# Experts ordered by tile count from a table made on the chip, with register-addressed weights

**Trace summary.** How to read it: one execution, slowest core, us unless ns; L and a number is a source line. 1 busy time by engine, 2 the same in 40 slices (tenths; PEclk the granted TensorE clock), 3 DMA queues, 4 the chain that set the end, 5 groups by cost and what they waited for, 6 DMA issues and landing times. The chain is left out here.

```text
span 1364.4 us, 23781 instructions
## 1 busy us (share of the span) xinstructions
PE 1295.2 (95%) x7590; PEld 1139.6 (84%) x7591; DVE 883.3 (65%) x1733; ACT 712.7 (52%) x1391; POOL 415.4 (30%) x323
## 2 busy tenths in 40 slices
PE   5999999999999999899999999999839999999996
PEld 4888888888888888798989898989638888888885
DVE  6888888888888888764656565656476615533251
ACT  5888888888888887643222222222335425342241
POOL 3444444444444410022222222222243313222131
PEclk9999999999999999899999999999959999999998
DMA  6133332222232210453010101000156614423110
GB/s 198 52 90 90 89 89 89 89 89 89 89 89 89 89 55 19 162 166 108 1 47 0 46 0 46 0 24 1 41 192 253 198 70 154 161 69 135 41 32 27
DMA packets 65697, 114.76 MB, mean 84 GB/s; under 512 B 5392, under 2 KB 31136, under 8 KB 65650
## 3 DMA queue, kind: packets, MB, share of 16 engines
q1 hardware_dynamic: 61138, 101.84, 23.3%
q0 software_dynamic: 4512, 12.33, 2.9%
HBM read 89.41 MB, written 16.61 MB: 78 GB/s over the span
## 5 line engine op out<-in xcount | busy, mean ns | idle before, releaser
L446 DVE TENSOR_TENSOR pT_l<-tp,pT_h 128x512 fp32r<-128x512 f32 (+1 forms) x432 | 229.4, 553 | 57.5 <-ACT pT_h L360 52.5
L360 ACT ACTIVATE pT_h<-tp 128x512 fp32r<-128x512 f32 (+1 forms) x432 | 205.0, 495 | 89.1 <-PE tp L578 84.6
L578 PE MATMUL tp<-ident,prob 128*128 128x128 f32 x1296 | 208.2, 280 | 4.3 <-DVE pT_l L446 1.6
L790 ACT ACTIVATE ex<-hid 128x384 f32<-128x384 f32 x96 | 47.2, 492 | 281.1 <-PE hid L880 281.1
L757 POOL TENSOR_TENSOR g_l<-g_f,g_h 128x384 fp32r<-128x384 f32 x96 | 98.4, 1025 | 302.1 <-ACT g_h L770 302.1
L541 PE MATMUL sc<-kT,qT 128*128 128x512 f32 (+1 forms) x480 | 178.2, 373 | 11.2 <-ACT prob L398 10.1
L452 DVE TENSOR_REDUCE own_max<-sc 128x1 f32<-128x1024 f32 x144 | 175.0, 1215 | 11.0 <-PE sc L541 11.0
L398 ACT ACTIVATE prob<-sc,neg_max 128x1152 f32<-128x1152 f32 x144 | 176.1, 1223 | 3.7 <-DVE negated L487 3.7
L564 PE MATMUL out_ps<-pT_h,v_hl 128*128 128x256 f32 (+1 forms) x576 | 171.7, 314 | 1.2 <-DVE x_raw L462 1.1
L541 PE MATMUL sc<-kT,qTs 128*128 128x512 f32 (+1 forms) x480 | 170.0, 356 | 0.0
L564 PE MATMUL out_ps<-pT_l,v_hl 128*128 128x256 f32 (+1 forms) x576 | 161.5, 297 | 0.0
(11 more groups left out here) (202 smaller groups left out, 2735.2 us busy)
## 6 DMA issues: line engine op xcount, KB each, us to landing
we_raw<-in_moe_w_dram SPq DMA_DIRECT2D x64, 512.0 KB, 4.3
qTs<-qT SPq DMA_DIRECT2D x32, 320.0 KB, 4.0
stage_k<-in_k_dram SPq DMA_DIRECT2D x16, 576.0 KB, 4.1
stage_q<-in_q_dram SPq DMA_DIRECT2D x16, 576.0 KB, 5.7
v_raw<-in_v_dram SPq DMA_DIRECT2D x16, 576.0 KB, 6.7
inv_bc<-rs_dram SPq DMA_DIRECT2D x32, 144.0 KB, 3.0
xT_dram<-x_out SPq DMA_DIRECT2D x16, 288.0 KB, 2.2
x_f<-xT_dram SPq DMA_DIRECT2D x6, 768.0 KB, 5.0
```

What stands on the lines that cost most here:

```text
L360: nc.scalar.activation(pT_h[:, j:j + n, at:at + P], bank(odd, r)[:, 0:n * P].rearrange("p (j n) -> p j n", n=P), ACT.Copy).then_inc(high_d ...
L446: nc.vector.tensor_tensor(pT_l[:, j:j + n, at:at + P], bank(odd, r)[:, 0:n * P].rearrange("p (j n) -> p j n", n=P), pT_h[:, j:j + n, at:at ...
L578: last = nc.tensor.transpose(bank(buf, r)[:, n * P:(n + 1) * P], prob[buf][:, j * P:(j + 1) * P], ident[:, :])
L790: nc.scalar.activation(ex[:, fc % RING, :], hid[fc % RING][:, 0:N], ACT.Exp).then_inc(ex_ready, 1)
```

**Starting point.**

| what | before |
|---|---|
| time, median of 3 runs | 1367.4 us |
| span of the profiled execution | 1364.4 us |
| PE busy | 1295.2 us (95%) |
| DVE busy | 883.3 us (65%) |
| ACT busy | 712.7 us (52%) |
| POOL busy | 415.4 us (30%) |
| experts' first up projection starts | 1017.28 us |
| ReLU operations in the trace, two per tile | 54 |

**Computes.**

```python
logits = xn @ en.T / tau
expert_idx = np.argmax(logits, axis=1)
...
gate_w = probs[np.arange(N), expert_idx]
out = np.zeros((N, D), dtype=np.float32)
for e in range(E):
    mask = expert_idx == e
    if not mask.any():
        continue
    h = np.maximum(x[mask] @ w1[e], 0.0)
    out[mask] = gate_w[mask, None] * (h @ w2[e])
```

**Modification.** The table now holds, in the order of the tile counts (largest first, ties by number), each slot's first tile and its expert, then the number of experts with two tiles or more (LARGE) and the last slot (LAST). An expert without tokens gets no tile, and one tile is enough. The loop over slots is one loop for experts of two tiles or more and one for the single-tile slots that remain. The buffer of the split weights is an offset in a register. Every slot's first tile splits the weights of the next slot; after the last slot the chunks are released without a load. The weights are loaded by an expert index from the table, the first ones too, and no longer wait for the first gather.

```diff
-MIN_TILES = 2
+SLOTS = 9
+FIRST, EXPERT, LARGE, LAST, TABLE = 0, SLOTS + 1, 2 * SLOTS + 1, 2 * SLOTS + 2, 2 * SLOTS + 3
...
-    def load(self, sp, e):
+    def load(self, sp, e, before):
 
         for c in range(self.CHUNKS):
...
+            if before is not None:
+                self.wait_free(sp, c, before)
...
-                src, size = self.w1_v[e, :, c * n:(c + 1) * n, :], self.F
+                src, size = self.w1_v[bass.ds(e, 1), :, c * n:(c + 1) * n, :], self.F
...
+    def load_none(self, sp, before):
+
+        for c in range(self.CHUNKS):
+            self.wait_free(sp, c, before)
+            sp.nop(nofuse=True).then_inc(self.loaded[c], 16)
...
-    def up(self, w, k, n):
+    def up(self, w, off, k, n):
 
-        return w[:, k * self.F + n * 512:k * self.F + (n + 1) * 512]
+        return w[:, bass.ds(off + (k * self.F + n * 512), 512)]
 
-    def down(self, w, c):
+    def down(self, w, off, c):
 
-        return w[:, self.n + c * DM:self.n + (c + 1) * DM]
+        return w[:, bass.ds(off + (self.n + c * DM), DM)]
...
-    def sync(sp):
-        weights.load(sp, 0)
...
         link(V.tensor_reduce(tiles[:, :], more[:, :, :], AX.X, ALU.add))
-        link(V.tensor_scalar(tiles[:, :], tiles[:, :], float(MIN_TILES), None, ALU.max))
-        link(V.tensor_tensor_scan(ends[:, :], ones_e[:, :], tiles[:, :], 0.0, ALU.mult, ALU.add))
-        V.tensor_copy(table[:, 1:E + 1], ends[0:1, :])
-        link(V.tensor_tensor(starts[:, :], ends[:, :], tiles[:, :], ALU.subtract))
+        link(V.scalar_tensor_tensor(key[:, :], tiles[:, :], float(E), e_iota[:, :], ALU.mult, ALU.subtract))
+        link(V.tensor_tensor(larger[:, :, :], key[:, :].unsqueeze(1).broadcast_to([P, E, E]), key[:, :].unsqueeze(2).broadcast_to([P, E, E]), ALU.is_gt))
+        link(V.tensor_reduce(order[:, :], larger[:, :, :], AX.X, ALU.add))
...
+        V.tensor_tensor(larger_tiles[:, :, :], larger[:, :, :], tiles[:, :].unsqueeze(1).broadcast_to([P, E, E]), ALU.mult)
+        V.tensor_tensor(in_slot[:, :, :], by_expert(order, SLOTS), by_slot(SLOTS), ALU.is_equal)
+        V.tensor_tensor(earlier[:, :, :], by_expert(order, SLOTS + 1), by_slot(SLOTS + 1), ALU.is_lt)
+        link(V.tensor_scalar(two[:, :], tiles[0:1, :], 2.0, 0.0, ALU.is_ge, ALU.add, accum_out=table_f[:, LARGE:LARGE + 1]))
+        V.tensor_scalar(any_tile[:, :], tiles[0:1, :], 1.0, 0.0, ALU.is_ge, ALU.add, accum_out=table_f[:, LAST:LAST + 1])
+        V.tensor_tensor(slot_e[:, :, :], in_slot[:, :, :], by_expert(e_iota, SLOTS), ALU.mult)
+        link(V.tensor_tensor(earlier[:, :, :], earlier[:, :, :], by_expert(tiles, SLOTS + 1), ALU.mult))
+        link(V.tensor_reduce(table_f[:, EXPERT:EXPERT + SLOTS], slot_e[:, :, :], AX.X, ALU.add))
+        V.tensor_reduce(table_f[:, FIRST:FIRST + SLOTS + 1], earlier[:, :, :], AX.X, ALU.add)
+        link(V.tensor_scalar(table_f[:, EXPERT:EXPERT + SLOTS], table_f[:, EXPERT:EXPERT + SLOTS], float(E), E - 1.0, ALU.add, ALU.min))
+        link(V.scalar_tensor_tensor(table_f[:, LAST:LAST + 1], table_f[:, LAST:LAST + 1], -1.0, table_f[:, LARGE:LARGE + 1], ALU.add, ALU.max))
+        V.tensor_copy(table[:, :], table_f[:, :]).then_inc(table_ready, 1)
+
+        link(V.tensor_reduce(starts[:, :], larger_tiles[:, :, :], AX.X, ALU.add))
...
         def all_experts(eng, tile):
...
-            with eng.Fori(0, E // 2 - 1) as i:
-                for par in range(2):
-                    one(2 * i + par, par, True)
-            one(E - 2, 0, True)
-            one(E - 1, 1, False)
+            with eng.Fori(0, large) as s:
+                first = entry(eng, FIRST + s, 0, most - 2)
+                end = entry(eng, FIRST + 1 + s, 2, most)
+                off = eng.snap((s % 2) * weights.size)
+                tile(first, off, s)
+                with eng.Fori(first + 1, end) as j:
+                    tile(j, off, None)
+            with eng.Fori(large, last + 1) as s:
+                first = entry(eng, FIRST + s, 2, most - 1)
+                off = eng.snap((s % 2) * weights.size)
+                tile(first, off, s)
...
         def _(sp):
-            route_sync(sp)
-            sp.wait_ge(gathered, 16)
-            for e in range(1, E):
-                weights.load(sp, e)
+            sp.wait_ge(table_ready, 1)
+            weights.load(sp, entry(sp, EXPERT, 0, E - 1), None)
+            last = entry(sp, LAST, 1, SLOTS - 1)
+            with sp.Fori(0, last) as s:
+                weights.load(sp, entry(sp, EXPERT + 1 + s, 0, E - 1), s)
+            weights.load_none(sp, last)
...
-    SLOT_TILES = NTOK // P + MIN_TILES * (E - 1) + 2
+    SLOT_TILES = NTOK // P + (E - 1) + 1 + 2
```

More of the change, by code:

```diff
@@ L937, in __init__, with wait_free @@
         self.raw = sb("we_raw", [P, 2 * n])
-        self.high = [sb(f"we_high{i}", [P, 2 * n], F32R) for i in range(2)]
-        self.rest = [sb(f"we_rest{i}", [P, 2 * n], F32R) for i in range(2)]
-        self.n = n
+        self.high, self.rest = (sb(f"we_{x}", [P, 4 * n], F32R) for x in ("high", "rest"))
+        self.n, self.size = n, 2 * n
         self.loaded = [sem(f"we_loaded{c}") for c in range(self.CHUNKS)]
         self.rounded, self.dve_rest, self.pool_rest = (sem(s) for s in ("we_rounded", "we_dve_rest", "we_pool_rest"))
-    def load(self, sp, e):
+    def wait_free(self, sp, c, s):
+        if c in self.POOL_CHUNKS:
+            sp.wait_ge(self.pool_rest, len(self.POOL_CHUNKS) * s + self.POOL_CHUNKS.index(c) + 1)
+        else:
+            sp.wait_ge(self.dve_rest, len(self.DVE_CHUNKS) * s + self.DVE_CHUNKS.index(c) + 1)
+    def load(self, sp, e, before):
         for c in range(self.CHUNKS):
[L947 to L950, removed]
+            if before is not None:
+                self.wait_free(sp, c, before)
             at = slice(c * self.cols, (c + 1) * self.cols)
@@ L957, in load @@
                 c2 = c - self.CHUNKS // 2
[L958 to L970, removed]
-        done = self.pool_rest if c in self.POOL_CHUNKS else self.dve_rest
-        ops.tensor_tensor(self.rest[par][:, at], self.raw[:, at], self.high[par][:, at], ALU.subtract).then_inc(done, 1)
@@ L974, in wait_split @@
-    def wait_split(self, pe, e):
-        pe.wait_ge(self.dve_rest, len(self.DVE_CHUNKS) * e + len(self.DVE_CHUNKS))
-        pe.wait_ge(self.pool_rest, len(self.POOL_CHUNKS) * e + len(self.POOL_CHUNKS))
-    def up(self, w, k, n):
-        return w[:, k * self.F + n * 512:k * self.F + (n + 1) * 512]
-    def down(self, w, c):
-        return w[:, self.n + c * DM:self.n + (c + 1) * DM]
-def route(nc, sb, ps, sem, scores, y_scale, weights, ident, table, ids, gates, routed):
-    E = table.shape[1] - 1
+                src, size = self.w2_v[bass.ds(e, 1), :, c2 * n:(c2 + 1) * n, :], DM
@@ new lines, in load, with at, round @@
+            sp.dma_start(self.raw[:, at].rearrange("p (k f) -> p k f", f=size), src.rearrange("e p k f -> (e p) k f")).then_inc(self.loaded[c], 16)
+    def load_none(self, sp, before):
+        for c in range(self.CHUNKS):
+            self.wait_free(sp, c, before)
+            sp.nop(nofuse=True).then_inc(self.loaded[c], 16)
+    def at(self, off, c):
+        return bass.ds(off + c * self.cols, self.cols)
+    def round(self, act, s, off, c):
+        act.wait_ge(self.loaded[c], 16 * s + 16)
+        self.nc.scalar.activation(self.high[:, self.at(off, c)], self.raw[:, self.at(0, c)], ACT.Copy).then_inc(self.rounded, 1)
@@ new lines, in subtract, with wait_split @@
+    def subtract(self, eng, ops, s, off, c):
+        eng.wait_ge(self.rounded, self.CHUNKS * s + c + 1)
+        done = self.pool_rest if c in self.POOL_CHUNKS else self.dve_rest
+        ops.tensor_tensor(self.rest[:, self.at(off, c)], self.raw[:, self.at(0, c)], self.high[:, self.at(off, c)], ALU.subtract).then_inc(done, 1)
+    def wait_split(self, pe, s):
+        pe.wait_ge(self.dve_rest, len(self.DVE_CHUNKS) * s + len(self.DVE_CHUNKS))
+        pe.wait_ge(self.pool_rest, len(self.POOL_CHUNKS) * s + len(self.POOL_CHUNKS))
@@ L996, in route @@
+    def up(self, w, off, k, n):
+        return w[:, bass.ds(off + (k * self.F + n * 512), 512)]
+    def down(self, w, off, c):
+        return w[:, bass.ds(off + (self.n + c * DM), DM)]
+def route(nc, sb, ps, sem, scores, y_scale, weights, ident, table, ids, gates, table_ready, routed):
+    E = weights.w1_v.shape[0]
     NT = NTOK // P
@@ L1009, in route @@
     more = sb("more", [P, E, NT])
-    tiles, ends, starts, ones_e = (sb(n, [P, E]) for n in ("tiles", "ends", "starts", "ones_e"))
+    tiles, key, starts, order = (sb(n, [P, E]) for n in ("tiles", "order_key", "starts", "order"))
+    larger, larger_tiles = sb("larger", [P, E, E]), sb("larger_tiles", [P, E, E])
+    in_slot, slot_e = sb("in_slot", [1, SLOTS, E]), sb("slot_e", [1, SLOTS, E])
+    earlier = sb("earlier", [1, SLOTS + 1, E])
+    two, any_tile = sb("two_tiles", [1, E]), sb("any_tile", [1, E])
+    table_f = sb("table_f", [1, table.shape[1]])
     token_i = sb("token_i", [P, NT], I32)
@@ L1017, in route @@
```

(82 more changed lines are left out.)

**After the run.** The kernel now needs 4.6% less time.

The changed kernel takes 1303.88 us (median of 4 runs, 1302.75 to 1305.15) beside 1368.11 us for the kernel before on the same chip: ratio 0.9535, 95% interval 0.952 to 0.955. The prediction was 1305 us, between 1297 and 1325.

A forecast was written before the change was run, and what follows sets the result against it. TensorE was taken as the only limit from 1017 us to the end, its tiles gapless at 12.35 us. Sum: 1367.4 - 74.1 + 2.5 + 2 + 6 = about 1304; predicted 1305 us, between 1297 and 1325.

The forecast's parts named there:

- the six filler tiles: Tiles without tokens among the 27 that TensorE runs; removing 6 at 12.35 us each was to save 74.1 us.
- The count of tiles: Read from stores that move nothing: counts 7, 5, 5, 2, 1, 1, so 21 tiles where 27 run.
- +2.5 for the table: About 13 more small VectorE operations, 0.17 to 0.3 us each, on the path to the ids: about +2.5 us.
- +2 for the crowded gather: First weights wait for the table; their rounding and the second slot's loads crowd the first gather: about +2 us.
- The exposed splits of the next weights: Splits end some 3 us after their tile, showing before the next slot after a lone tile and at the end: +6.
- The risk that the prediction put first on the other side: Computing register addresses for 21 x 48 matmuls costs TensorE's queue 75 ns more each than hidden, eating all 74 us: 1378 us.

**Why the prediction was right in its sum, and where single steps missed.**

The main cause of the gain is the six filler tiles that TensorE no longer computes, at 12.35 us each, 74.1 us. Three things show it. The kernel before ran 27 tiles and the kernel after 21, with the step between tiles at 12.35 and 12.37 us. Six gathers and the weights of two experts are missing from the DMA queues. And with every expert put back to two tiles in the new structure, 28 tiles, the kernel took 1389.6 us: the new order, the loops and the table saved nothing without the tiles. Nor did the two experts' weight loads hold TensorE up: it waited for no weights between two tiles of the kernel before, and a step is the same with a change of the weights or without, to about 0.1 us. The register addresses alone, with the rolled loop, took 1368.4 us beside 1367.9.

The count of tiles. The prediction read it from the stores: a store with all its rows out of bounds moves nothing. It gave 7, 5, 5, 2, 1 and 1. The trace after has 21 gates, and new weights are split in its 1st, 8th, 13th, 18th, 20th and 21st tile, which are those counts. This step carried the sum: from the averages of the profile before nobody could have said whether one tile or nine would go.

The routing, forecast at +2.5 for the table and +2 for the crowded gather, took +5.1 us in the traces, from the start of the routing to the first up projection (30.9 and 36.0 us). The sum was nearly right, the parts were not; they are -0.6 at the ids, +1.1 and +3.4 at the gather and +1.2 ahead of the first matmul:

- The table's operations cost +2.2 us on VectorE, as forecast, but the ids came 0.6 us earlier after the start of the routing. The smaller slot tables took 0.7 us less, and the late load of the first weights, which now wait for the table, moved one of GpSimd's two subtractions behind the ids: two of VectorE's took 2.35 us instead of 4.52. That was luck in the timing. With every expert put back to two tiles and the same late load both of GpSimd's fell ahead of the ids, VectorE's two took 4.50 us, and the ids came 25.4 us after the start of the routing instead of 22.2; a larger slot table is a part of that.
- The gather took 7.4 us beside the second expert's loads instead of 4.0, +3.4, and was issued 1.1 us later behind GpSimd's subtraction. With the loads held until the gather had landed it took 3.5 us, and although the ids then came 2.1 us later the first projection started 3.0 us earlier. But that kernel's time was 1302.9 us beside 1303.9: in its trace 0.3 us went in the first tile and 1.3 us in the last up projection, which took 8.56 us instead of 7.30 behind the wait for the last weights.
- TensorE stood still for 1.2 us between the rounded rows (1022.83 us) and its first matmul (1024.06 us). It reads the table only behind the transposes, four entries where there were two. That is read from the code and the gap; no run took the reads away. The prediction did not have this term.

The exposed splits of the next weights, forecast at +3 before the last single-tile expert and +3 at the end, measured 3.7 and 2.8 us. The forecast read them from the store of the third tile, 4.8 us behind TensorE against 1.7 us undisturbed; the undisturbed one is 2.0 us in the trace, which makes 2.8. Without the split on the last tile the last gate started 0.7 us behind the last matmul instead of 3.2. The term that was missing is the clock: behind the 3.7 us wait TensorE was granted 0.51 of full speed, the 1.2 GHz level, and the last up projection took 7.30 us instead of 5.44, +1.9. With one tile forced on the two empty experts there were three such waits of 3.6 us and three slow projections of 7.1 to 8.4 us, and the kernel took 1340.6 us. Over all runs seven such waits stand in five traces, and the projection behind them took 7.1 to 8.6 us, 1.6 to 3.1 us too long. The Trainium skill, "TensorE: Matmul & The Clock Gate", section "Part 1: The HAM clock gate", has two levels of the clock and the lower one behind idle time; by that rule a wait is paid twice, and the trace agrees, with 0.51 behind a wait and 1.00 before it.

The account of the two spans: -74.1 for the tiles, +5.1 for the routing, -0.9 for the first tile (14.7 us instead of 15.6), +0.3 for the other steps, +3.7 and +1.9 for the last change of the expert, +2.8 for the last gate, -1.6 from the last store's issue to the end, and +1.7 because the routing itself began later, ahead of anything that the change touches. That is -61.1 us, and the spans differ by 61.2. The first tile took 14.2 to 15.7 us over the eight traces, so the 0.9 us is no more than its spread. The medians differ by 64.2 us. These 3 us come from which executions were profiled: the one after took 1304.99 us, 1.1 us over its median, and the one before, by our estimate from its span and the 1.8 us that lie between span and time after, 1366.2 us, 1.9 us below its median. The 1.6 us at the end are not explained by any run.

That the median fell within 1.1 us of the forecast is therefore partly luck. The count of the tiles and the step carried it; the clock (+1.9) and the wait ahead of the first matmul (+1.2) were missing, the ids came 3.1 us sooner than its +2.5 says, the gather cost 4.5 us instead of 2, and the end of the kernel and the spread of the executions made up for the rest.

The risk that the prediction put first on the other side, 75 ns for each register-addressed matmul, did not come: the step of 12.37 us leaves less than 1 ns for each of 48.

**What to carry to other kernels.**

Where one engine is gapless through equal pieces of work, count the pieces that do nothing; a scatter whose queue moves no bytes gives them away, and here each was worth one step of 12.35 us. Then look at the pieces that have become short: an expert with one tile cannot hide the split of the next expert's weights. With two of them at the end there was one wait, with four there were three, and with two tiles in every expert none; and each wait cost a second time in the clock. Before a load or a subtraction is moved off a chain, look at which engine it stood beside: here the late loads cost the first gather 4.5 us and gave 2.1 us back at the ids, and undoing both gained at most 1.5 us by the medians.

**What the runs showed of the hardware.**

- A matmul whose moving operand is addressed by a register costs the same here as one with a fixed address: 12.35 us for a tile of 48 in both, and 309.30 beside 308.93 us for 25 steps.
- Behind a wait of 3.6 us TensorE ran at the lower level of its clock. In the changed kernel it was granted 1.00 during the wait, 0.51 for the first 2.6 us behind it, and 1.00 again from 1282.0 us on. Seven such waits in five kernels cost 1.6 to 3.1 us each, so the cost of the same wait varies by about as much as some of the effects measured here.
- VectorE and GpSimd hold each other up on subtractions with two operands in SBUF: one of VectorE takes 1.21 us alone and up to 3.4 us beside GpSimd, whose own takes 2.35 alone and 3.4 to 3.5 beside VectorE's. The Trainium skill, "SBUF — State Buffer", section "Who interferes with whom", calls the port pair that the two engines share an exclusive lock, and says that a VectorE instruction with two inputs in SBUF contends with a GpSimd instruction that reads SBUF; the trace agrees, since 1.21 + 2.35 = 3.56 us is about the longest that either took.
- A first gather of 128 rows landed in 3.5 to 4.0 us alone (four kernels) and in 6.0 to 8.8 us beside weight loads (four kernels), which kept the DMA engines 77% to 84% busy with their own packets.
